# Padded value rows, later first weights, and value pooling as a product with 0/1 matrices on TensorE, in a kernel of pooled and banded attention with two gated MLP layers

## The chip, the cores and the metric

One core of one Trainium2 chip. The metric is the device time of one execution in microseconds (us), median of several runs.

## What is computed

The inputs q, k, v have shape 4 x 8 x 576 x 64 (batch, heads, tokens, head size). Attention is computed twice and added: once on tokens averaged in fours (144 of them), each result repeated four times, and once among neighbours less than four tokens apart. The result, laid out as 2304 tokens x 512, goes through two gated MLPs with 1536 inner columns.

```python
q_d = q.reshape(B, H, Sd, factor, D).mean(axis=3)     # the same for k_d, v_d; factor = 4
out_up = np.repeat(sm_attn(q_d, k_d, v_d), factor, axis=2)
mask = np.abs(pos[:, None] - pos[None, :]) < factor
attn = softmax(where(mask, scale * q @ k.T, -1e9))
x = out_up + attn @ v                                 # then to (tokens, 512)
x = (sigmoid(x @ w_gate) * (x @ w_val)) @ w_out       # first MLP
g = x @ w2_gate
x = (g * sigmoid(g) * (x @ w2_val)) @ w2_out          # second MLP
```

All is float32. In the MLPs a float32 value is split into a rounded high half and a low half, and three products of halves are added.

## The kernel before

**Units.** The attention has 16 units, one for each batch and pair of heads (4 x 4). The 128 partitions hold the two heads of a unit side by side. A unit has five blocks of 116 queries against windows of 122 keys: four "full" ones (`FULL = 4`) and a last one, called "rest" with the pooled part. q and k come transposed, 128 rows of 2 x 576 (`load_qk`, L187). The values come twice: as `v_win`, five windows of 122 rows (L191), and as `v_pool`, 72 rows of 2 x 4 x 128 (L190), where the four rows to be added lie side by side. Both raise the semaphore `v_in` of one of four slots (`AHEAD = 4`).

**Order of the work.** Each engine has its order written out, and semaphores tie them together. In the turn of the loop for unit u:

- TensorE (`unit`, L757): scores of unit u+1 in full blocks (L667 adds the mask, L673 the products), `weigh_full` of unit u-1 (L737), the rest of the transposes of u-1 (L716, L723), the rest of the scores of u+1 (L685, L688, L694), the full transposes of u (L707), `weigh_rest` of u-1 (L746, L752). The scores wait for the exponentials of unit u.
- ScalarE (`unit`, L403): copies the full transposes of u-1 (L380), the rest of the exponentials of u (L364, L371), copies the rest of the transposes of u-1 (L386, L388, L391), the full exponentials of u+1 (L354).
- VectorE (`unit`, L560): inverse sums of u (L522, L528) and the normalisation of its full part (L533, twice), the maxima of u+1 (`top_full`, L496) and `negate` (L515), which frees the exponentials of u+1; then the same for the rest (L533, L538, L503, L505), and of unit u-1 `copy_pooled` (L543) and `combine` (L554).
- POOL: `pool_v` (L309, L311, L313) and `pool_qk` (L296, L298, L300), three additions of four rows each, for values and for q and k.
- SP issues all loads and stores in one queue. Ahead of the loop it issues q/k and v of four units, and behind these the weight blocks 0 and 1 (`load_weights`, L248, L249). In the loop: q/k of unit u+4 once the scores of u are done, the store of unit u once it is combined (L201), v of unit u+4.

**Weights.** A block of the MLP weights (24 in all, 768 KB each) goes through one of two raw buffers. ScalarE copies the high half (`split_hi`, L397), POOL subtracts to get the low half (`split_lo`, L319; VectorE does block 1, L611). ScalarE does block 0 between its units 0 and 1 (L419). POOL does it behind the pooling of unit 14. A raw buffer is loaded again when its low half is done.

**From attention to MLP.** When the stores of the first batch are in, SP loads the first 512 tokens of x (`load_x`, L211). ScalarE makes the high half of x (L401), POOL the low half (L337). TensorE weaves the last two units with the first MLP block (`tile` with `start`, L840): `weigh_full` and `turn_rest` of unit 14, `turn_full` of unit 15, `weigh_rest` of 14, the high products (`first_high`, L791), `weigh_full` and `turn_rest` of unit 15, the low products (`first_low`, L801 and L802, which wait for the low half of x), `weigh_rest` of 15. From there on it is the MLP alone (L812 to L814, L831 to L833).

Of the kernel before, what the change touches and what calls it, by code (L numbers as in the profile page):

```python
# [15 lines left out]
POOLED = 4  # L16
# [20 lines left out]
QT = SD // 2  # L37

# [36 lines left out]
def build(nc, qk_t, v_win, v_pool, constants, weights, out):  # L75
    with ExitStack() as ctx:
# [23 lines left out]
        with ExitStack() as att:  # L100
# [4 lines left out]
            vw_in = ab("vw_in", [KB, AHEAD, BLOCKS, P])  # L105
            vp_in = ab("vp_in", [QT, AHEAD, 2, POOLED, P])
# [18 lines left out]
        ident = consts[:, 0:P]  # L125
        w_slot += [sb(f"w_slot{f}", [P, 2, 3, DC, P], F32R) for f in range(EARLY_W, FB)]
# [10 lines left out]
        v_step = sem("v_step")  # L137
# [40 lines left out]

        def pooled_scores(head):
            return ps[0:QT, SCORE_BANK[1][head], POOL_COL:POOL_COL + 2 * SD]  # L180

# [3 lines left out]
        def _(sp):  # L185
# [3 lines left out]
            def load_v(u, slot):  # L189
                sp.dma_start(vp_in[:, slot].rearrange("p a r d -> p (a r d)"), v_pool[u]).then_inc(v_in[slot], 16)  # L190
# [57 lines left out]
            load_weights(0)  # L248
            load_weights(1)  # L249
# [7 lines left out]

            for par in range(2):
                sp.wait_ge(x_stored[par], 16 * DC // 2)
# [28 lines left out]
        def _(pool):  # L288
# [13 lines left out]
            def pool_v(h, i, first=False):  # L302

                u, slot, rounds, par = AHEAD * h + i, i % AHEAD, h + i // AHEAD, i % 2
                v4 = vp_in[:, slot]
                pool.wait_ge(v_in[slot], 32 * (rounds + 1))
                if not first:
                    pool.wait_ge(combined, u - 1)
                nc.gpsimd.tensor_tensor(v_sum[:, par], v4[:, :, 0, :], v4[:, :, 1, :], ALU.add).then_inc(v_step, 1)  # L309
                pool.wait_ge(v_step, 2 * u + 1)  # L310
                nc.gpsimd.tensor_tensor(v_sum[:, par], v_sum[:, par], v4[:, :, 2, :], ALU.add).then_inc(v_step, 1)  # L311
                pool.wait_ge(v_step, 2 * u + 2)
                nc.gpsimd.tensor_tensor(v_sum[:, par], v_sum[:, par], v4[:, :, 3, :], ALU.add).then_inc(v_pooled, 1)  # L313

# [7 lines left out]
            pool_qk(0, 0)  # L322
            pool_qk(0, 1)
            for i in range(2):
                pool_v(0, i, first=True)
                pool_qk(0, i + 2)
            with pool.Fori(0, ROUNDS - 1) as h:
                for i in range(2, AHEAD + 2):
                    pool_v(h, i)
                    pool_qk(h, i + 2)  # L330
            pool_v(ROUNDS - 1, 2)
# [589 lines left out]
```

## Time and profile before

| | us |
|---|---|
| median of 3 runs | 1084.77 |
| lowest and highest of them | 1081.71, 1085.23 |
| the profiled execution | 1082.15 |
| its span (first to last instruction) | 1080.4 |
| TensorE busy | 1024.5 |
| VectorE, ScalarE, POOL busy | 360.0, 313.8, 172.4 |
| mean granted TensorE clock | 0.957 |

Times in the profile are from the span's start. "PE" is TensorE's products, "PEld" its weight loads, DVE is VectorE, ACT is ScalarE, SP is the engine that issues the DMAs and "SPq" its queue. A float32 product is recorded as two instructions. The granted clock is 1.00 for 2.4 GHz and 0.50 for 1.2 GHz; in a stretch with both the mean is shown. The DMA share is the mean busy share of the core's 16 DMA engines. Behind an instruction stands, in brackets, how long its engine was idle and whose work ended that.

### The profile page before, as it was taken

Reading aid. Unit: us, or ns where it says so; the run is one execution under the profiler, and the core shown is the slowest. Engines: PE = TensorE matmul, PEld = TensorE weight load, DVE = VectorE, ACT = ScalarE, POOL = GpSimd, SP = SyncE. Lnnn points to the kernel's source line nnn. Section 1 sums busy time; section 2 is a strip of 40 time slices with the busy share of each in tenths; the row PEclk is TensorE's granted clock in tenths of the full one; section 3 lists DMA queues with packets and bytes.
Section 4 is the critical chain, followed back from the end, with each engine's and each line's share of the span. In section 5 each row is a group of like instructions: output and inputs, shape, how many; then the busy total and the mean of one; then the engine's idle time right before and its main releaser. Section 6 shows DMA issues by size and latency. Waiting matters only on the chain.

```text
span 1080.4 us, 13963 instructions
## 1 busy us (share of the span) xinstructions
PE 1024.5 (95%) x5574; PEld 892.9 (83%) x5574; DVE 360.0 (33%) x620; ACT 313.8 (29%) x856; POOL 172.4 (16%) x127
## 2 busy tenths in 40 slices
PE   6288987999999999999999999999999999999998
PEld 4276765888888888889999988888888888999998
DVE  4099877211311131121131142233223222322322
ACT  3378666432211121121123341121112111211211
POOL 4055556543000000000004541000000000000000
PEclk7589787999999999999999999999999999999999
DMA  5344443530200020001032340002002000200000
GB/s 167 105 154 163 147 159 110 187 108 30 78 1 1 1 68 0 0 29 40 1 116 98 117 156 1 1 1 78 1 1 64 4 0 0 69 1 1 31 1 30
DMA packets 22186, 62.59 MB, mean 58 GB/s; under 512 B 1504, under 2 KB 5600, under 8 KB 22144
## 3 DMA queue, kind: packets, MB, share of 16 engines
q1 hardware_dynamic: 22144, 62.00, 17.1%
q8 instruction: 29, 0.48, 0.2%
q14 instruction: 13, 0.11, 0.0%
HBM read 47.84 MB, written 14.16 MB: 57 GB/s over the span
## 4 chain that ended last, share of the span: by engine, by line
PE 85%; DVE 5%; DMA 5%; SPq 2%; issue 1%; ACT 0%; DVEq 0%; ACTq 0%
PE ps L812 18%; PE ps L813 18%; PE ps L814 18%; PE ps L831 9%; PE ps L833 9%; PE ps L832 9%; DMA qk_in<-in_qk_t 3%; DMA w_raw<-in_weights 2%; DVE p_loc L533 1%; SPq L190 1%; DVE p_pool L538 1%; SPq L187 1%; PE ps L737 1%; DVE top L496 1%; PE ps L707 1%
## 5 line engine op out<-in xcount | busy, mean ns | idle before, releaser
L812 PE MATMUL ps<-x_hi,w_slot 128*128 128x512 f32 (+1 forms) x952 | 349.5, 367 | 1.8 <-DVE x_lo L585 1.8
L813 PE MATMUL ps<-x_lo,w_slot 128*128 128x512 f32 (+1 forms) x952 | 349.3, 367 | 0.0
L814 PE MATMUL ps<-x_hi,w_slot 128*128 128x512 f32 (+1 forms) x952 | 349.3, 367 | 0.0
L629 DVE TENSOR_TENSOR prod<-ps,sig 128x512 f32<-128x512 f32 (+1 forms) x120 | 76.6, 638 | 378.0 <-PE ps L814 357.4
L812 PEld LDWEIGHTS ps<-x_hi,w_slot 128*128 128x128 f32 x952 | 178.7, 188 | 24.6 <-DVE x_lo L585 2.2
L814 PEld LDWEIGHTS ps<-x_hi,w_slot 128*128 128x128 f32 x952 | 178.7, 188 | 22.1
L813 PEld LDWEIGHTS ps<-x_lo,w_slot 128*128 128x128 f32 x952 | 178.7, 188 | 22.1
L831 PE MATMUL ps<-h_hi,w_slot 128*128 128x512 f32 (+1 forms) x480 | 176.4, 367 | 0.0
L833 PE MATMUL ps<-h_hi,w_slot 128*128 128x512 f32 (+1 forms) x480 | 176.2, 367 | 0.0
L832 PE MATMUL ps<-h_lo,w_slot 128*128 128x512 f32 (+1 forms) x480 | 176.2, 367 | 0.0
L442 ACT ACTIVATE sig<-ps 128x512 f32<-128x512 f32 (+1 forms) x120 | 66.7, 556 | 356.4 <-PE ps L814 356.3
L452 ACT ACTIVATE h_hi<-prod 128x512 fp32r<-128x512 f32 (+1 forms) x120 | 70.9, 591 | 291.1 <-DVE prod L629 290.2
L319 POOL TENSOR_TENSOR w_slot<-w_raw,w_slot 128x1536 fp32r<-128x1536 f32 x23 | 80.8, 3515 | 383.2 <-ACT w_slot L397 383.2
L633 DVE TENSOR_TENSOR h_lo<-prod,h_hi 128x512 fp32r<-128x512 f32 (+1 forms) x120 | 78.4, 653 | 73.8 <-ACT h_hi L452 73.3
L623 DVE TENSOR_TENSOR sig<-ps,sig 128x512 f32<-128x512 f32 (+1 forms) x60 | 38.3, 638 | 189.2 <-ACT sig L442 189.2
L831 PEld LDWEIGHTS ps<-h_hi,w_slot 128*128 128x128 f32 x480 | 90.1, 188 | 11.7 <-DVE h_lo L633 0.2
L832 PEld LDWEIGHTS ps<-h_lo,w_slot 128*128 128x128 f32 x480 | 90.1, 188 | 11.2
L833 PEld LDWEIGHTS ps<-h_hi,w_slot 128*128 128x128 f32 x480 | 90.1, 188 | 11.2
L737 PE MATMUL ps<-pt_loc,vw_in 122*64 122x116 f32 x256 | 23.1, 343 | 28.4 <-ACT pt_loc L380 23.6
L354 ACT ACTIVATE p_loc<-ps,bias 116x122 f32<-116x122 f32 x128 | 44.2, 370 | 11.5 <-DVE bias L515 11.4
L737 PEld LDWEIGHTS ps<-pt_loc,vw_in 122*64 122x64 f32 x256 | 18.5, 184 | 31.6 <-issue 30.9
L397 ACT ACTIVATE w_slot<-w_raw 128x1536 fp32r<-128x1536 f32 x24 | 35.4, 1477 | 29.0 <-DMA w_raw<-in_weights 29.0
(76 smaller groups left out, 659.8 us busy)
## 6 DMA issues: line engine op xcount, KB each, us to landing
w_raw<-in_weights SPq DMA_DIRECT2D x24, 768.0 KB, 4.4
qk_in<-in_qk_t SPq DMA_DIRECT2D x16, 576.0 KB, 15.3
x_raw<-activations SPq DMA_DIRECT2D x6, 1024.0 KB, 6.9
vw_in<-in_v_win SPq DMA_DIRECT2D x16, 305.0 KB
vp_in<-in_v_pool SPq DMA_DIRECT2D x16, 288.0 KB
activations<-x_out SPq DMA_DIRECT2D x16, 288.0 KB, 8.1
activations<-y_out SPq DMA_DIRECT2D x3, 1024.0 KB, 5.1
x_raw<-activations SPq DMA_DIRECT2D x4, 768.0 KB, 6.7
```

The lines of the kernel that those rows point to most:

```text
L319: nc.gpsimd.tensor_tensor(slot[:, 1, :], w_raw[:, B % 2, :], slot[:, 0, :].bitcast(F32), ALU.subtract).then_inc(w_lo_done, 1)
L442: nc.scalar.activation(sig[:, 0:n], ps[:, GV_BANKS[f % 2][0], 0:n], ACT.Sigmoid).then_inc(sig_done, 1)
L452: nc.scalar.activation(h_hi[:, f % 2, 0:n], prod[:, f % 2, 0:n], ACT.Copy).then_inc(h_hi_done, 1)
L629: nc.vector.tensor_tensor(prod[:, f % 2, 0:n], value, sig[:, 0:n], ALU.mult).then_inc(prod_done, 1)
L633: nc.vector.tensor_tensor(h_lo[:, f % 2, 0:n], prod[:, f % 2, 0:n], h_hi[:, f % 2, 0:n].bitcast(F32), ALU.subtract).then_inc(h_lo_done, 1)
L737: last = nc.tensor.matmul(ps[HD * a:HD * (a + 1), OUT_BANK[0], QB * blk:QB * (blk + 1)], vw_in[:, slot, blk, HD * a:HD * (a + 1)], pt_loc[ ...
L812: nc.tensor.matmul(ps[:, bank, 0:n], w[:, 0, :], x_hi[:, c, 0:n], start=(c == 0), stop=False)
L813: nc.tensor.matmul(ps[:, bank, 0:n], w[:, 0, :], x_lo[:, c, 0:n], start=False, stop=False)
L814: last = nc.tensor.matmul(ps[:, bank, 0:n], w[:, 1, :], x_hi[:, c, 0:n], start=False, stop=(c == DC - 1))
L831: nc.tensor.matmul(dst, w[:, 0, :], h_hi[:, f % 2, 0:n], start=(f == 0), stop=False)
L832: nc.tensor.matmul(dst, w[:, 0, :], h_lo[:, f % 2, 0:n], start=False, stop=False)
L833: last = nc.tensor.matmul(dst, w[:, 1, :], h_hi[:, f % 2, 0:n], start=False, stop=(f == FB - 1))
```

## The change

- The value windows are laid out with 128 rows, of which the last six are zero and not used. The second layout of the values, `v_pool`, and its load are gone.
- The constants gain 6 x 72 columns: for each half of the pooled tokens and each of three windows a matrix of 0 and 1 that adds the four rows of a pooled token.
- `gather_v` on TensorE multiplies these with the windows of a unit, six float32 products (122 rows, 72 x 128), into columns 256 to 511 of the second output bank. It stands right ahead of `weigh_full` of the same unit, and waits for the window and for `combine` of the unit before.
- `take_v` on VectorE copies the result to `v_sum`, behind the normalisation of the full part of the next unit and ahead of `top_full`.
- `weigh_rest` waits for `v_pooled` before its first product and no more before its third.
- POOL's `pool_v` is gone.
- `load_weights(0)` and `(1)` go behind SP's loop. `split_hi(0)` goes behind ScalarE's unit 15, ahead of the high half of x. POOL's `split_lo(0)` stands behind the last `pool_qk`, ahead of the low half of x.

```diff
-            vw_in = ab("vw_in", [KB, AHEAD, BLOCKS, P])
-            vp_in = ab("vp_in", [QT, AHEAD, 2, POOLED, P])
+            vw_in = ab("vw_in", [V_ROWS, AHEAD, BLOCKS, P])
...
-            consts = ab("consts", [P, P + BLOCKS * KB])
+            consts = ab("consts", [P, P + BLOCKS * KB + 6 * QT])
...
             def load_v(u, slot):
-                sp.dma_start(vp_in[:, slot].rearrange("p a r d -> p (a r d)"), v_pool[u]).then_inc(v_in[slot], 16)
                 sp.dma_start(vw_in[:, slot].rearrange("p a d -> p (a d)"), v_win[u]).then_inc(v_in[slot], 16)
...
             load_v(AHEAD - 1, AHEAD - 1)
-            load_weights(0)
-            load_weights(1)
 
             with sp.Fori(0, BATCH - 1) as b:
...
                     load_v(u + AHEAD, c)
 
+            load_weights(0)
+            load_weights(1)
             for par in range(2):
...
             unit(0, 0, before=False)
-            split_hi(0)
             with act_e.Fori(0, UNITS // 2 - 1) as h:
...
             unit(u, 1, after=False)
+            split_hi(0)
             act_e.wait_ge(x_in, 16)
...
+            def take_v(u, par):
+                dve.wait_ge(v_gathered, u + 1)
+                if not isinstance(u, int) or u > 1:
+                    dve.wait_ge(weighed, 2 * (u - 1))
+                nc.vector.tensor_copy(v_sum[:, par].rearrange("p n d -> p (n d)"),
+                                      ps[0:QT, OUT_BANK[1], 256:256 + 2 * P]).then_inc(v_pooled, 1)
...
                 norm_local(u, FULL, LA, par)
+                if before:
+                    take_v(u - 1, pn)
                 if after:
                     top_full(n, pn)
...
+            def gather_v(h, i):
+                u, slot, rounds = AHEAD * h + i, i % AHEAD, h + i // AHEAD
+                pe.wait_ge(v_in[slot], 16 * (rounds + 1))
+                if not isinstance(u, int) or u > 0:
+                    pe.wait_ge(combined, u)
+                for n in range(2):
+                    for w, blk in enumerate(POOL_BLOCKS[n]):
+                        last = nc.tensor.matmul(gathered(n), gather[:, n, w, :], vw_in[0:KB, slot, blk, :],
+                                                start=(w == 0), stop=(w == 2))
+                last.then_inc(v_gathered, 1)
...
                 pe.wait_ge(pt_ready, 4 * (u + 1))
+                pe.wait_ge(v_pooled, u + 1)
...
-                pe.wait_ge(v_pooled, u + 1)
...
                 scores_full(h, i + 1)
                 if before:
+                    gather_v(h, i - 1)
                     weigh_full(h, i - 1)
...
                     u, h = UNITS - 1, ROUNDS - 1
+                    gather_v(h, AHEAD - 2)
                     weigh_full(h, AHEAD - 2)
...
                     first_high()
+                    gather_v(h, AHEAD - 1)
                     weigh_full(h, AHEAD - 1)
...
+    windows = np.zeros((UNITS, V_ROWS, BLOCKS * P), np.float32)
+    windows[:, :KB] = np.stack([by_unit[:, k0:k0 + KB, :] for k0 in K0], axis=2).reshape(UNITS, KB, BLOCKS * P)
```

## Rows read from the trace of the kernel before

**Rows 1.** Stretches: start:end, length, busy by engine (instructions), PEclk, DMA share, GB/s
```profile
23.79:46.90 23.11, 0.00 (x0) 0.03 (x1) 0.89 (x2) 2.62 (x6) 4.68 (x6) 0.50 0.42 137
...
46.90:55.46 8.56, 8.56 (x60) 7.09 (x60) 2.67 (x7) 7.53 (x39) 0.00 (x0) 0.50 0.01 3
55.46:164.12 108.66, 92.48 (x939) 73.94 (x937) 96.10 (x194) 80.27 (x391) 62.23 (x69) 0.84 0.48 158
105.31:117.95 12.64, 10.85 (x79) 8.92 (x79) 8.67 (x18) 8.28 (x39) 5.84 (x8) 0.59 0.51 173
142.51:155.70 13.19, 10.67 (x79) 8.74 (x79) 7.71 (x18) 8.09 (x38) 5.07 (x7) 0.61 0.51 166
164.12:177.04 12.92, 8.01 (x79) 6.41 (x79) 12.64 (x20) 8.69 (x42) 8.78 (x7) 0.81 0.32 123
...
188.34:1080.40 892.06, 887.23 (x4328) 784.88 (x4325) 228.70 (x359) 198.05 (x322) 79.24 (x25) 1.00 0.12 40
```

**Rows 2.** Who waited for whom, whole span: us in total, times, longest us
```profile
POOL qk_sum L296 <- DMA qk_in<-in_qk_t: 43.5, 13, 4.6
...
ACT w_slot L397 <- DMA w_raw<-in_weights: 29.0, 2, 24.1
```

**Rows 3.** Timeline, ScalarE: start us, length us, instruction, idle before it
```profile
44.28 1.49 ACT L397 ACTIVATE w_slot<-w_raw 128x1536 fp32r<-128x1536 f32 x1 [24.11 <-DMA w_raw<-in_weights]
```

**Rows 4.** Two stretches as in rows 1, then DMA issues: count, KB, us to landing
```profile
18.00:23.00 5.00, 4.45 (x26) 3.45 (x26) 4.90 (x9) 2.17 (x14) 3.24 (x4) 0.50 0.13 51
...
34.00:37.00 3.00, 0.00 (x0) 0.00 (x0) 0.00 (x0) 0.00 (x0) 0.00 (x0) 0.50 1.02 310
...
w_raw<-in_weights SPq DMA_DIRECT2D x24, 768.0 KB, 4.4
...
vw_in<-in_v_win SPq DMA_DIRECT2D x16, 305.0 KB
...
consts<-in_constants SPq DMA_DIRECT2D x1, 369.0 KB, 4.2
```

**Rows 5.** Timeline, TensorE, a turn at full clock
```profile
80.92 0.70 PE L667 MATMUL ps<-mask_r,ident_r 116*116 116x488 f32 x2 [0.84 <-ACT p_loc L354]
...
82.58 1.01 PE L737 MATMUL ps<-pt_loc,vw_in 122*64 122x116 f32 x16
...
83.78 0.67 PE L723 MATMUL ps<-consts,p_pool 72*72 72x72 f32 x8
```

**Rows 6.** Timeline, ScalarE and then TensorE, the same turn
```profile
84.53 0.52 ACT L391 ACTIVATE pt_pool<-ps 72x432 f32<-72x432 f32 x1
85.93 0.36 ACT L354 ACTIVATE p_loc<-ps,bias 116x122 f32<-116x122 f32 x1 [0.88 <-DVE bias L515]
...
88.85 0.70 PE L667 MATMUL ps<-mask_r,ident_r 116*116 116x488 f32 x2 [1.55 <-ACT p_loc L354]
```

**Rows 7.** Timeline, VectorE: start-up, then from one turn to the next
```profile
13.07 1.24 DVE L533 TENSOR_TENSOR p_loc<-p_loc,inv 116x488 f32<-116x488 f32 x2
...
80.96 0.29 DVE L543 COPY pooled_out<-ps 128x144 f32<-128x144 f32 x1
...
84.54 1.16 DVE L496 TENSOR_REDUCE top<-ps 116x8 f32<-116x976 f32 x1
...
89.61 0.78 DVE L522 SCALAR_TENSOR_TENSOR total_eps<-total,repeats 116x8 f32<-116x8 f32 x1
...
98.00 0.16 DVE L522 SCALAR_TENSOR_TENSOR total_eps<-total,repeats 116x8 f32<-116x8 f32 x1
```

**Rows 8.** Timeline, VectorE and POOL, last turn and tail
```profile
169.96 4.67 DVE L538 TENSOR_TENSOR p_pool<-p_pool,inv 72x576 f32<-72x576 f32 x1
...
170.59 3.43 POOL L319 TENSOR_TENSOR w_slot<-w_raw,w_slot 128x1536 fp32r<-128x1536 f32 x1
...
181.55 4.99 POOL L337 TENSOR_TENSOR x_lo<-x_raw,x_hi 128x512 fp32r<-128x512 f32 x4 [7.53 <-ACT x_hi L401]
...
185.32 2.83 DVE L611 TENSOR_TENSOR w_slot<-w_raw,w_slot 128x1536 fp32r<-128x1536 f32 x1 [0.41 <-ACT w_slot L397]
```

More of the change, by code:

```diff
@@ L37 @@
 QT = SD // 2
+V_ROWS = 128
+POOL_BLOCKS = ((0, 1, 2), (2, 3, 4))
+OWN = tuple(K0[1:]) + (SEQ,)
 FULL = BLOCKS - 1
@@ L72, in pooled_group, with build @@
     return 2 * head + half
-def build(nc, qk_t, v_win, v_pool, constants, weights, out):
+def build(nc, qk_t, v_win, constants, weights, out):
     with ExitStack() as ctx:
@@ L125, in build @@
         ident = consts[:, 0:P]
+        gather = consts[0:KB, P + BLOCKS * KB:].rearrange("p (n w m) -> p n w m", n=2, w=3)
         w_slot += [sb(f"w_slot{f}", [P, 2, 3, DC, P], F32R) for f in range(EARLY_W, FB)]
@@ L136, in build @@
         qk_pooled = sem("qk_pooled")
-        v_step = sem("v_step")
+        v_gathered = sem("v_gathered")
         v_pooled = sem("v_pooled")
@@ L177, in last_scores, with gathered @@
             return ps[0:QB, SCORE_BANK[1][head], LAST_COL:LAST_COL + KB]
+        def gathered(n):
+            return ps[0:QT, OUT_BANK[1], 256 + P * n:256 + P * (n + 1)]
         def pooled_scores(head):
@@ L300, in pool_qk @@
                 nc.gpsimd.tensor_tensor(qk_sum[:, par], qk_sum[:, par], four[:, :, :, 3], ALU.add).then_inc(qk_pooled, 1)
[L302 to L313, printed above, removed]
             def split_lo(B):
@@ L320, in split_lo @@
                                         ALU.subtract).then_inc(w_lo_done, 1)
-            pool_qk(0, 0)
-            pool_qk(0, 1)
             for i in range(2):
-                pool_v(0, i, first=True)
-                pool_qk(0, i + 2)
+                pool_qk(0, i)
             with pool.Fori(0, ROUNDS - 1) as h:
                 for i in range(2, AHEAD + 2):
-                    pool_v(h, i)
-                    pool_qk(h, i + 2)
-            pool_v(ROUNDS - 1, 2)
+                    pool_qk(h, i)
+            for i in range(2, AHEAD):
+                pool_qk(ROUNDS - 1, i)
             split_lo(0)
@@ L612, in _ @@
                                     ALU.subtract).then_inc(w_lo_done, 1)
+            take_v(UNITS - 1, 1)
             copy_pooled(UNITS - 1)
@@ L885, in lay_out @@
     by_unit = v.reshape(BATCH, DC, 2, SEQ, HD).transpose(0, 1, 3, 2, 4).reshape(UNITS, SEQ, P)
-    windows = np.stack([by_unit[:, k0:k0 + KB, :] for k0 in K0], axis=2).reshape(UNITS, KB, BLOCKS * P)
-    pooled = by_unit.reshape(UNITS, 2, QT, POOLED, P).transpose(0, 2, 1, 3, 4).reshape(UNITS, QT, 2 * POOLED * P)
+    windows = np.zeros((UNITS, V_ROWS, BLOCKS * P), np.float32)
+    windows[:, :KB] = np.stack([by_unit[:, k0:k0 + KB, :] for k0 in K0], axis=2).reshape(UNITS, KB, BLOCKS * P)
     row, col = np.arange(QB)[:, None], np.arange(KB)[None, :]
@@ L898, in lay_out @@
                         for g, x, o in zip(gates, values, outs)])
-    constants = np.zeros((P, P + BLOCKS * KB), np.float32)
+    gather = np.zeros((KB, 2, 3, QT), np.float32)
+    for n in range(2):
+        for w, blk in enumerate(POOL_BLOCKS[n]):
+            for key in range(KB):
+                token = K0[blk] + key
+                if token < OWN[blk] and token // (POOLED * QT) == n:
+                    gather[key, n, w, token // POOLED - QT * n] = 1.0
+    constants = np.zeros((P, P + BLOCKS * KB + 6 * QT), np.float32)
     constants[:, :P] = np.eye(P)
-    constants[:QB, P:] = mask.reshape(QB, -1)
+    constants[:QB, P:P + BLOCKS * KB] = mask.reshape(QB, -1)
+    constants[:KB, P + BLOCKS * KB:] = gather.reshape(KB, -1)
     return {
-        "qk_t": np.concatenate([per_unit(q), per_unit(k)], axis=2), "v_win": np.ascontiguousarray(windows),
-        "v_pool": np.ascontiguousarray(pooled), "constants": constants,
+        "qk_t": np.concatenate([per_unit(q), per_unit(k)], axis=2), "v_win": windows,
+        "constants": constants,
         "weights": np.ascontiguousarray(weights),
```

9 lines of the change are left out of this document (4 added, 5 removed).

## The prediction

> **What bounds the kernel now.** I read the stretches of the span by stage first. Nearly all of the time is the two MLP layers: 892.06 us in which TensorE is busy for 887.23 us at full clock [rows 1]. The change touches nothing there, so at most the 188.34 us ahead of it can move. In that part the reader is to see four things. A stretch of 23.11 us in which TensorE does nothing. Twelve turns of the attention loop (from the scores of unit 3 to those of unit 15) in 108.66 us, two of them of 12.64 and 13.19 us with a clock share near 0.6. A last turn of 12.92 us. And a tail of 11.3 us up to the low halves of the first MLP product.
>
> The waits say what stands behind these. ScalarE waited 29.0 us for weights, and POOL 43.5 us for q and k [rows 2]. The hole is one wait of ScalarE: its copy of the first weights ran at 44.28 us, after 24.11 us of waiting, and it stands in ScalarE's queue ahead of everything that unit 1 needs [rows 3].
>
> Why do 768 KB of weights take so long, when they usually land 4.4 us after issue? Between 18 and 23 us the DMA engines are busy for a share of 0.13 at 51 GB/s; between 34 and 37 us, with only 128-row tiles moving, the share is 1.02 at 310 GB/s [rows 4]. A share of 0.13 is two engines of sixteen. The load that can be in flight then is the value window of 122 rows, 305 KB, which takes some 6.1 us at 51 GB/s; four of them, and whatever is queued behind them on those two engines, make 24 us. In the loop the same two engines carry the window (305 KB) and their sixteenths of q/k (72 KB of 576) and the store (36 of 288), with some 48 KB of the pooled value: 461 KB, 9 us at that rate, a little more than a turn of compute. So q and k come late time after time, and twice a turn grows by over 4 us.
>
> **The turn of the loop.** I take the one at full clock from 80.92 us. TensorE starts the scores when the exponentials are done, starts weighing at 82.58 (1.66 us later), and ends the last transposes at 84.45 [rows 5]. ScalarE's copy of them ends at 85.05. The next eight exponentials start at 85.93, and TensorE starts again at 88.85, 2.92 us on [rows 6]. If nothing else were late, the turn through TensorE and ScalarE would be 85.05 − 80.92 + 2.92 = 7.05 us. VectorE is slower: from its reduction at 84.54 to the next unit's first step at 89.61 is 5.07 us with POOL mostly idle, two short steps take 0.42 us, the two normalisations of p_loc 1.24 us when POOL is idle, 6.7 us together; but the turn from 89.61 to 98.00 took 8.39 us, so 1.7 us come from running beside POOL's six additions [rows 7].
>
> **The change, part by part.**
>
> *Weights 0 and 1 later.* ScalarE no longer stands still between units 0 and 1. TensorE was done with the scores of unit 2 at about 23.3 us and began to weigh unit 0 at 46.90. It now begins after the gather (2.8 us at half clock, below) and about 0.6 us later for the larger constants (585 KB for 369 KB [rows 4], 216 KB at some 350 GB/s): 26.7. Gain 20.2 us. What is late next is TensorE itself, which stays at half clock there. The two weight DMAs go behind the last value load on SP's queue, ahead of the load of x and the stores of units 12 and 13. These have a full turn, some 8 us, against a few us; even the 7.7 us which the pair's issue took on crowded rings would do.
>
> *Value rows 122 to 128, and no second load.* Window loads (320 KB) go to all sixteen engines, about 1 us each; 16 loads of 288 KB are gone. The two long turns lose their excess over an ordinary 8.3 us: 4.3 + 4.9 = 9.2 us. POOL's 16 times three value additions go, hidden except for their effect on VectorE.
>
> *Gather on TensorE.* Six products a unit, each recorded as two instructions, 12 of 128 columns. The nearest row: 16 instructions of 116 columns in 1.01 us, two of them side by side each time, so eight places [rows 5]: 0.126 us a place, scaled to 128 columns 0.139, so 1.67 us for twelve. The lower end is the bare streaming, 2 × 128 columns at 2.4 GHz, 0.107 each, 1.28 us. I take 1.4, and twice that, 2.8, at half clock. It lies on the path: TensorE does it ahead of weighing and ahead of the transposes that ScalarE must copy before the next exponentials. The turn through TensorE and ScalarE becomes 7.05 + 1.4 = 8.45 us.
>
> *take_v on VectorE.* A copy of 144 columns from PSUM took 0.29 us [rows 7]; 256 columns make 0.43. It stands ahead of top_full of the next unit, with a wait for the gather. Behind that wait in VectorE's queue are top_full, negate and all of the rest half, and ScalarE waits for negate. The gather ends 1.66 + 1.4 + 0.1 = 3.2 us into the turn; take_v, top_full (1.16) and negate (0.17) bring it to 5.0, still before ScalarE is free at 5.5, so the wait is hidden by 0.5 us. VectorE's own sum is 6.7 + 0.43 = 7.1, plus half of the 1.7 us beside POOL (three additions instead of six): 8.0. With the whole 1.7 it is 8.9. So a turn is 8.45 us if TensorE and ScalarE bind and at most 8.9 if VectorE does. I take 8.6. The new wait of weigh_rest for v_pooled is 3 us early; the waits for combine and for the window, now at the gather, were at weigh_full, 1.4 us later, and VectorE's combine ends about a us into the turn, again just before.
>
> *The twelve turns.* The first, now at 35.3 us, was 8.77 us with the clock rising inside; the gather at half clock makes it 11.6. Eleven at 8.6 give 94.6. Together 106.2 against 108.66 [rows 1]: gain 2.5. The gather gives back most of what the DMA stalls cost.
>
> *The last turn.* VectorE's p_pool took 4.67 us instead of 0.75, because POOL split the first weights (3.43 us) beside it [rows 8]. That split is now later: gain 3.9. The Trainium skill, "SBUF — State Buffer" (the section on the shared port pair), says that a VectorE operation with two inputs in SBUF and a GpSimd operation shut each other out entirely; the trace agrees here, as p_pool ends 0.6 us after POOL's split.
>
> *The tail.* ScalarE now copies weights 0 (1.49 us) ahead of x; POOL splits them (3.43) and only then makes x_lo (4.99), for which the low products wait [rows 3, 8]. From the point where weigh_full of unit 14 began (177.04): gather 1.4, from weighing to the end of ScalarE's copy 2.47, then 1.49 + 3.43 + 4.99, in all 13.8 us where it was 11.3. Loss 2.5, and up to 5.3 if VectorE's split of weights 1 (2.83) holds POOL up. With TensorE at half clock there (0.61 now) up to 3.9 more. I take 4.
>
> **Sum.** 20.2 + 2.5 + 3.9 − 4 = 22.6. The profiled execution took 1082.15 us, its span 1080.4; 1082.15 − 22.6 = 1059.6, so 1060. The median of the three runs, 1084.77, lies 2.6 above that execution, within their spread of 3.5 us.
>
> **The rivals.**
>
> *A, the forecast*: 0.62, 1050 to 1070.
>
> *B, the clock is worse.* TensorE is busy for 92.48 of the 108.66 us [rows 1]; the gather fills its gaps, and the clock fell after a gap such as the 1.55 us ahead of 88.85 [rows 6], so fewer falls are likely. But at half clock a turn is TensorE alone: 8.56 us without the scores [rows 1], twice 1.66 for these, and 2.8, together 14.7. If a third of the turns are so, the mean is 10.6, twelve are 128 where I have 106, and the time is 1081, less the 3 us that the first turn has already in the sum: 1078. Chance 0.14.
>
> *C, the other side.* The clock never rises in the loop, since the gather parts the scores from the weighing and nothing is dense enough. Break-even is where the turns eat 20.1 us: a mean of 10.7 us a turn. At 14.7 the twelve are 176, 70 us more than I have, and the time 1130. For it: half clock lasted from 46.90 to 55.46 us and beyond, with TensorE busy throughout [rows 1]. Against: it did rise, and the loop had 0.84 on average [rows 1]. The Trainium skill, "TensorE: Matmul & The Clock Gate" (Part 4), holds that transposes don't count as busy for the full clock; by that rule the loop's transposes would help C. Chance 0.08.
>
> *D, it doesn't do what it says.* The slow loads are slow for another reason than 122 rows (their 2560-byte rows, say), and 128 rows don't spread. The windows then keep two engines busy 8 us a turn, just under compute; the hole is gone all the same. Some 1066. Chance 0.05. The Trainium skill, "DMA: Bandwidth & Descriptors" (why a DMA increments by 16), says that the engine count is the largest divisor of the row count up to 16: two for 122, sixteen for 128.
>
> *E, the stall moves to the MLP's start.* Weights 2 are issued when split 0 is done, now some 9 us into the tail, and ScalarE must copy them before its first sigmoid; the first stores of x and x of the next tile queue behind on SP. Landing in 4.4 us leaves 2 us of cover; on crowded rings, as at the start, it costs 5 to 12. Then 1065 to 1071. Chance 0.11.
>
> **Numbers.** The range reaches from all turns at 8.1 us (1052, and 2 for the tail) to case B: 1050 to 1080. What can be told from no change is 0.3%, 3.3 us. Faster 0.88 (A, D, E and most of B), same 0.04, slower 0.08.
>
> **What would show it.** The first 60 us without a hole in TensorE, weighing of unit 0 at 26 to 27 us. DMA share near 1 or near 0, not 0.13, and no wait of POOL for q/k. L667 starts 8.4 to 8.9 us apart, with clock share above 0.9 there. p_pool never above 1.3 us. x_lo later than TensorE by 1 to 4 us. An MLP of 892 us. Wrong would be turns over 10 us, by the clock or by take_v, or a new hole at the end.

## The result, and the profile after the change

The changed kernel takes 1054.0 us (median of four runs, 1052.1 to 1056.3) where the kernel before took 1085.0 on the same chip: a ratio of 0.971, 95% interval 0.967 to 0.975. The profiled execution took 1054.82 us, its span 1053.0 (before: 1082.15 and 1080.4). So 27.4 us are gone from the span; the forecast had 22.6.

The stages come first, cut where rows 1 cut them; the last row shows the stretch of rows 4 in which two DMA engines were busy. The columns are those of rows 1.

```profile
31.58:132.02 100.44, 94.12 (x1080) 76.54 (x1081) 88.48 (x205) 80.11 (x397) 29.39 (x34) 1.00 0.47 156
132.02:141.22 9.20, 7.84 (x90) 6.41 (x91) 7.71 (x21) 7.51 (x36) 0.00 (x0) 1.00 0.36 139
141.22:156.53 15.31, 11.11 (x104) 8.57 (x104) 6.77 (x13) 11.78 (x28) 9.95 (x6) 0.97 0.35 111
156.53:1053.00 896.47, 891.73 (x4324) 788.09 (x4324) 227.21 (x359) 195.09 (x318) 76.79 (x22) 0.99 0.12 39
18.00:23.00 5.00, 4.59 (x26) 3.22 (x24) 4.86 (x10) 5.00 (x27) 2.92 (x3) 0.50 0.01 2
```

Put against [rows 1], the span's 27.4 us come out as follows. "Start" is all that lies ahead of the scores of unit 3.

| stage | before | after | gained | forecast |
|---|---|---|---|---|
| start | 55.46 | 31.58 | 23.9 | 20.2 |
| twelve turns | 108.66 | 100.44 | 8.2 | 2.5 |
| last turn | 12.92 | 9.20 | 3.7 | 3.9 |
| tail | 11.30 | 15.31 | -4.0 | -4 |
| MLP | 892.06 | 896.47 | -4.4 | 0 |

Two rows of the waits (total, times, longest), of POOL and ScalarE, answer to [rows 2].

```profile
POOL qk_sum L301 <- DMA qk_in<-in_qk_t: 66.9, 13, 6.0
...
ACT w_slot L385 <- DMA w_raw<-in_weights: 4.0, 2, 3.4
```

And one of the DMA issues (count, KB, median us to landing) to [rows 4]:

```profile
qk_in<-in_qk_t SPq DMA_DIRECT2D x16, 576.0 KB, 4.3
```

and the same row of the kernel before:

```profile
qk_in<-in_qk_t SPq DMA_DIRECT2D x16, 576.0 KB, 15.3
```

ScalarE's 29.0 us of waiting for weights are down to 4.0. POOL's waiting for q and k has grown from 43.5 to 66.9 us although q/k now lands in 4.3 us where it took 15.3. This is a row to read with care. POOL has lost half of its work, so it stands ready as soon as a load is issued, and waits for the time that any load takes. No other engine is late for it.

The start and one warm turn, on TensorE:

```profile
23.81 2.59 PE L747 MATMUL ps<-vw_in,consts 122*72 122x128 f32 x12
26.33 1.02 PE L735 MATMUL ps<-pt_loc,vw_in 122*64 122x116 f32 x16
...
31.58 0.70 PE L665 MATMUL ps<-mask_r,ident_r 116*116 116x488 f32 x2 [0.53 <-ACT p_loc L342]
...
73.43 0.70 PE L665 MATMUL ps<-mask_r,ident_r 116*116 116x488 f32 x2 [0.53 <-ACT p_loc L342]
...
75.08 1.53 PE L747 MATMUL ps<-vw_in,consts 122*72 122x128 f32 x12
76.55 1.01 PE L735 MATMUL ps<-pt_loc,vw_in 122*64 122x116 f32 x16
77.74 0.67 PE L721 MATMUL ps<-consts,p_pool 72*72 72x72 f32 x8
...
81.80 0.70 PE L665 MATMUL ps<-mask_r,ident_r 116*116 116x488 f32 x2 [0.53 <-ACT p_loc L342]
```

And the other two engines in the same turn, VectorE first:

```profile
76.76 0.42 DVE L533 COPY v_sum<-ps 72x256 f32<-72x256 f32 x1 [0.98 <-PE ps L747]
77.10 1.16 DVE L484 TENSOR_REDUCE top<-ps 116x8 f32<-116x976 f32 x1
78.29 0.17 DVE L503 TENSOR_TENSOR bias<-top,neg_scale 116x8 f32<-116x8 f32 x1
...
78.07 0.36 ACT L374 ACTIVATE pt_loc<-ps 122x232 f32<-122x232 f32 x1 [1.69 <-PE ps L721]
...
78.91 0.36 ACT L342 ACTIVATE p_loc<-ps,bias 116x122 f32<-116x122 f32 x1
```

The turn is a chain through TensorE and ScalarE. The scores start at 73.43, the gather takes 1.47 us (75.08 to 76.55), weighing and transposes follow, ScalarE copies them, makes the exponentials from 78.91 on, and TensorE starts again at 81.80: 8.37 us. Every one of the twelve turns takes this long. VectorE waits 0.98 us for the gather and is still in time: its maxima are negated at 78.46, 0.45 us before ScalarE is free.

The last turn ends when VectorE has combined unit 13: TensorE stood 4.83 us for that before and stands 1.36 us now. Three rows of VectorE in this turn, the first from the kernel before:

```profile
165.28 2.21 DVE L533 TENSOR_TENSOR p_loc<-p_loc,inv 116x488 f32<-116x488 f32 x2
...
133.15 1.24 DVE L521 TENSOR_TENSOR p_loc<-p_loc,inv 116x488 f32<-116x488 f32 x2
135.33 0.42 DVE L533 COPY v_sum<-ps 72x256 f32<-72x256 f32 x1 [0.94 <-PE ps L747]
```

Last the tail: ScalarE, POOL, VectorE, then TensorE.

```profile
145.02 1.49 ACT L385 ACTIVATE w_slot<-w_raw 128x1536 fp32r<-128x1536 f32 x1
...
146.58 3.49 POOL L311 TENSOR_TENSOR w_slot<-w_raw,w_slot 128x1536 fp32r<-128x1536 f32 x1 [21.52 <-ACT w_slot L385]
150.02 6.46 POOL L326 TENSOR_TENSOR x_lo<-x_raw,x_hi 128x512 fp32r<-128x512 f32 x4
...
150.87 2.04 DVE L608 TENSOR_TENSOR w_slot<-w_raw,w_slot 128x1536 fp32r<-128x1536 f32 x1 [2.96 <-ACT w_slot L385]
...
156.53 0.79 PE L811 MATMUL ps<-x_lo,w_slot 128*128 128x512 f32 x1 [3.35 <-POOL x_lo L326]
157.13 0.63 PE L812 MATMUL ps<-x_hi,w_slot 128*128 128x512 f32 x1
...
162.62 0.40 PE L811 MATMUL ps<-x_lo,w_slot 128*128 128x512 f32 x1
```

POOL can begin its low half of the weights only at 146.58, makes the low half of x behind it, and that takes 6.46 us and not 4.99 [rows 8], as VectorE splits block 1 beside it. TensorE stands for 3.35 us. Then comes what was not forecast: the first products of the MLP run at half clock, 0.63 us each and 0.43 apart instead of 0.40 and 0.23. Two short stretches show it, the second of them 450 us later:

```profile
155.72:162.54 6.82, 6.01 (x14) 4.75 (x15) 0.00 (x0) 2.10 (x3) 4.18 (x2) 0.50 0.29 116
606.28:609.69 3.41, 3.41 (x9) 2.65 (x9) 1.58 (x3) 0.60 (x1) 0.00 (x0) 0.50 0.92 348
```

Some 14 products lose 0.2 us each in the first, 2.8 us; that leaves 1.6 us for the second, which at half clock for 3.41 us can cost 1.7. Together they are the MLP's 4.4. TensorE's idle time in the MLP has not grown (896.47 − 891.73 = 4.7 us, before 892.06 − 887.23 = 4.8).

### The profile page after: what moved, and what is told of

It reads as the page before. It is cut to its first block, busy times and chain, and to the rows that moved or that the text cites. A ratio compares the mean times of both kernels' runs of the same rounds, so it can differ in the third digit from the quotient of the medians.

```text
span 1053.0 us, 14289 instructions
## 1 busy us (share of the span) xinstructions
PE 1030.1 (98%) x5766; PEld 898.0 (85%) x5766; DVE 347.1 (33%) x636; ACT 311.2 (30%) x856; POOL 128.9 (12%) x79
## 4 chain that ended last, share of the span: by engine, by line
PE 92%; ACT 5%; POOL 1%; DVE 1%; issue 1%; DMA 0%; ACTq 0%; SPq 0%; DVEq 0%
PE ps L822 19%; PE ps L823 19%; PE ps L824 19%; PE ps L841 9%; PE ps L842 9%; PE ps L843 9%; ACT p_loc L342 4%; PE ps L747 2%; PE ps L671 2%; PE ps L735 1%; PE ps L665 1%; ACT pt_pool L379 1%; POOL x_lo L326 1%; PE ps L714 0%; DMA consts<-in_constants 0%
## 5 line engine op out<-in xcount | busy, mean ns | idle before, releaser
L342 ACT ACTIVATION_READ_ACCUMULATOR p_loc<-ps,bias 116x1 f32 x128 | 28.2, 220 | 0.0
L521 DVE TENSOR_TENSOR p_loc<-p_loc,inv 116x488 f32<-116x488 f32 (+1 forms) x48 | 27.4, 598 | 1.1
```

The lines of the kernel that those rows point to most:

```text
L342: last = nc.scalar.activation(p_loc[:, par, n, :], s[:, blk, :], ACT.Exp, bias=bias[:, par, n:n + 1], scale=SCALE, accum_out=total[:, par, ...
```

## The experiments

My theory after the result: (1) the hole at the start is gone for two reasons at once, later weights and loads that spread; (2) in the loop the DMA stalls are gone, and the turn is the chain through TensorE and ScalarE, with the gather in it at its full price; (3) the later weights cost the tail and the MLP's start what they no longer need to save. Rivals: that padding is what cured the loop, that VectorE and its copy set the turn, and that the tail is POOL's whatever one does. The "before" of all ratios is the kernel before, run on the same chip. The first four experiments ran on one chip (kernel before 1086.3 us), the other eight on another (1083.6 and 1084.0), and the changed kernel itself was timed once, beside 1085.0. Where one of the eight is held against the changed kernel, the ratios give a gain that is 1 to 2 us smaller than the medians do.

**Later weights alone**, on the kernel before:

```diff
-            load_weights(0)
-            load_weights(1)
             with sp.Fori(0, BATCH - 1) as b:
...
+            load_weights(0)
+            load_weights(1)
             for par in range(2):
...
             unit(0, 0, before=False)
-            split_hi(0)
...
             unit(u, 1, after=False)
+            split_hi(0)
```

> The kernel before with one part of the change: weights 0 and 1 loaded behind the loop and split behind unit 15. My theory (value windows of 122 rows hold two DMA engines, and this makes the first weights and then q and k late): the 23 us hole in TensorE near 24 us is gone, weighing of unit 0 starts at 25 us or earlier, but the DMA share stays at 0.13 for long stretches, POOL still waits over 35 us for q and k, and turns of 12 to 13 us stay in the loop. p_pool is never above 1.4 us. The tail grows by some 4 us. Time 1064 to 1070. Rival (the place of the weights is all there is to it, the row count does nothing): no turn over 9 us, time near 1054.

Measured: 1067.3 us, ratio 0.983 (0.981 to 0.986). Unit 0 is weighed at 23.3 us, so the hole is gone. But the twelve turns are now 119.25 us, and q/k lands 16.9 us after issue. The window of the twelve turns:

```profile
29.48:148.73 119.25, 98.84 (x937) 79.86 (x937) 93.66 (x191) 82.93 (x401) 65.00 (x72) 0.77 0.47 159
```

and a row of the waits:

```profile
PEld ps L673 <- DMA qk_in<-in_qk_t: 13.3, 8, 6.9
```

Here q and k are late for TensorE itself. One turn grows to 17.0 us, and four of the ten after it are 10.6 to 11.5. My reading is that the hole had been paying for something: while the compute engines stood still, the loads ran ahead of them. The experiment with both improvements and 122 rows, below, bears it out.

**Padding alone**, on the kernel before:

```diff
-            vw_in = ab("vw_in", [KB, AHEAD, BLOCKS, P])
+            vw_in = ab("vw_in", [P, AHEAD, BLOCKS, P])
...
+    windows = np.zeros((UNITS, P, BLOCKS * P), np.float32)
+    windows[:, :KB] = np.stack(...)
```

> The kernel before with one part of the change: value windows padded to 128 rows; the second value load, POOL's additions and the early weights stay. My theory: the window loads spread over 16 engines, all first loads are in by 18 us, so ScalarE's wait for weights falls from 24 us to under 4 us although they are not moved; no turn of 12 us; DMA share of 0.13 only gone where the window was the cause (the 72-row load may leave a share below 1). p_pool of 4.7 us in the last turn stays. Time 1050 to 1058. Rival (the hole is the weights' place in the queue, whatever the rows): the hole stays over 15 us and the time is 1070 or more.

Measured: 1061.3 us, 0.977 (0.974 to 0.980). ScalarE's wait for block 0 shrinks from 24.11 [rows 3] to 5.06 us, but does not go away, and TensorE's clock is at 0.50 behind it (24.0 to 41.1 us). The scores of unit 3 start at 37.53, 6.5 us later than with late weights as well (30.98, next), and that is more than the 3 us by which the time is above what I had expected. On ScalarE's timeline:

```profile
26.35 1.48 ACT L397 ACTIVATE w_slot<-w_raw 128x1536 fp32r<-128x1536 f32 x1 [5.06 <-DMA w_raw<-in_weights]
```

So padding cures most of the hole too: loads that spread let the weights land early. Its twelve turns take 105.61 us, about what they take with late weights as well (105.05, next), so with the second load in place it is padding that takes the stalls out of the loop.

**Both, with the values still pooled by POOL from a second load** (no gather; the two diffs above together).

> The kernel before with padding and late weights, but values still loaded twice and pooled on POOL: the change without its gather. My theory: the turn is set by VectorE beside POOL's six additions, 8.2 to 8.6 us, about the same as the 8.37 us with the gather, with some falls of TensorE's clock at the gaps; the gather neither gains nor costs much. Time 1050 to 1058. Rival (pooling on TensorE is what made the loop shorter): turns of 8.8 us or more, time 1060 or more.

Measured: 1055.0 us, 0.972 (0.969 to 0.976): not to be told from the whole change. The window of its twelve turns:

```profile
30.98:136.03 105.05, 87.57 (x936) 69.91 (x936) 100.53 (x190) 83.19 (x397) 64.74 (x72) 0.89 0.54 178
```

VectorE's normalisations in one of them:

```profile
75.73 2.16 DVE L533 TENSOR_TENSOR p_loc<-p_loc,inv 116x488 f32<-116x488 f32 x2
...
80.37 1.49 DVE L538 TENSOR_TENSOR p_pool<-p_pool,inv 72x576 f32<-72x576 f32 x1
```

VectorE is busy 100.53 of 105.05 us: here the turn, 8.75 us, is VectorE's, whose normalisations take 2.16 and 1.49 us beside POOL's six additions; they take 1.24 us when POOL is idle [rows 7] and 0.75 in the changed kernel. TensorE idles more, and its clock averages 0.89; one turn, wholly at half clock but for its end, takes 10.82 us. The gather brings the twelve turns from 105.05 to 100.44 us with the clock full all through. Of these 4.6 us it gives 2.8 back in the MLP (896.47 us against 893.65 here, by more half clock at its start and by the fall near 606 us), 0.6 at the start (31.58 against 30.98) and 0.3 between the loop and the MLP. What is left is 0.9 us, the difference of the two spans (1053.9 and 1053.0).

**The changed kernel with windows of 122 rows.**

```diff
-V_ROWS = 128
+V_ROWS = KB
```

> The changed kernel with value windows of 122 rows again. My theory: a window takes two engines for 6 us, with q/k and stores on the same two some 8.4 us a turn, as long as the turn itself; POOL waits for q and k, some turns grow by 1 to 4 us, DMA share 0.13 for long stretches. The head keeps its gain but for q/k of unit 3. Time 1057 to 1072. Rival (with the second load gone the DMA queue has room enough, the padding adds nothing): time 1054, all turns 8.37 us.

Measured: 1055.0 us, 0.972 (0.970 to 0.975). The theory that I had held likelier falls, and the rival stands: without the second load, and with the weights late, padding adds nothing. It is not that the loads spread anyway, as a stretch of the start shows, first with 122 rows and then in the changed kernel:

```profile
12.00:15.00 3.00, 2.08 (x12) 1.45 (x14) 1.61 (x4) 2.96 (x18) 0.00 (x0) 0.50 0.13 52
...
12.00:15.00 3.00, 1.63 (x6) 1.00 (x8) 2.38 (x6) 3.00 (x19) 1.74 (x2) 0.50 0.80 282
```

and the issue of q/k, with 122 rows:

```profile
qk_in<-in_qk_t SPq DMA_DIRECT2D x16, 576.0 KB, 12.1
```

The share is again 0.13, at 52 GB/s, and stays there until 23 us; with 128 rows it is 0.80 and all has landed by 15 us. q/k takes 12.1 us. But two engines now have to carry only the window, 305 KB, and their sixteenths of q/k and the store, 72 and 36 KB: 413 KB or 8.1 us at 52 GB/s (KB of 1024 bytes), just less than a turn of 8.37. In the kernel before it was 461 KB, 9.1 us, just more. The pace of the loads can be read off as well. POOL waits for each q/k load and then starts its additions, so the distance of these starts is the distance of the landings. In the kernel before, eight turns apart:

```profile
88.63 0.71 POOL L296 TENSOR_TENSOR qk_sum<-qk_in 128x288 f32<-128x288 f32 x1 [3.44 <-DMA qk_in<-in_qk_t]
...
164.93 0.72 POOL L296 TENSOR_TENSOR qk_sum<-qk_in 128x288 f32<-128x288 f32 x1 [3.79 <-DMA qk_in<-in_qk_t]
```

and here, nine turns apart:

```profile
54.51 0.71 POOL L301 TENSOR_TENSOR qk_sum<-qk_in 128x288 f32<-128x288 f32 x1 [5.64 <-DMA qk_in<-in_qk_t]
...
128.12 0.70 POOL L301 TENSOR_TENSOR qk_sum<-qk_in 128x288 f32<-128x288 f32 x1 [5.01 <-DMA qk_in<-in_qk_t]
```

That is a load every 9.5 us before and every 8.2 us here. The engine count goes by the rows, as the Trainium skill says ("DMA: Bandwidth & Descriptors", why a DMA increments by 16), and the two stretches, 0.13 against 0.80 from one constant, agree; whether it costs time hangs on what else the two engines have to do in a turn.

**The first weights early again**, in the changed kernel: loads ahead of the loop, `split_hi(0)` behind ScalarE's unit 0, and POOL's `split_lo(0)` behind its pooling of unit 3.

```diff
+            load_weights(0)
+            load_weights(1)
             with sp.Fori(0, BATCH - 1) as b:
...
-            for i in range(2):
+            for i in range(AHEAD):
                 pool_qk(0, i)
+            split_lo(0)
...
+            split_hi(0)
             with act_e.Fori(0, UNITS // 2 - 1) as h:
```

> The changed kernel with weights 0 and 1 loaded ahead of the loop again, the high half of block 0 made on ScalarE between units 0 and 1, and its low half on POOL behind the pooling of unit 3's q and k. My theory (with only one value load the weights land by 20 us, so the old place in the order costs nothing now, and what the late place costs is in the tail): no wait of ScalarE for weights over 1.5 us, weighing of unit 0 at 26 to 27 us as in the changed kernel; x_lo is started 4.9 us earlier, the low products of the first MLP block start 5 to 6 us earlier after the gather of unit 14 (9.5 instead of 15.3 us) and at full clock, 2 to 3 us more. Time 1044 to 1048. Rival (the weights have to be late: they still hold up ScalarE at the start, or POOL's 3.4 us beside VectorE costs as much as it saves): the head grows by 3 us or more, time 1051 or more.

Measured: 1045.7 us, 0.965 (0.964 to 0.967), 8 us better than the change by the medians (6.5 by the ratios), as expected. No hole (scores of unit 3 at 30.79), turns of 8.38, a tail of 10.43 us instead of 15.31, and an MLP of 892.05. The tail's window:

```profile
140.62:151.05 10.43, 10.08 (x105) 8.53 (x105) 6.54 (x12) 7.58 (x24) 5.01 (x4) 1.00 0.31 105
```

**Only the load and ScalarE's half early**, with POOL's half left where the change has it. This is the strict undoing of the move of the loads.

```diff
+            load_weights(0)
+            load_weights(1)
             with sp.Fori(0, BATCH - 1) as b:
...
+            split_hi(0)
             with act_e.Fori(0, UNITS // 2 - 1) as h:
```

> The changed kernel with weight blocks 0 and 1 loaded ahead of the loop and ScalarE's high half of block 0 made behind its unit 0, while POOL's low half of block 0 stays where the change has it, behind its last pooling of q and k. Theory: ScalarE has 1.5 us less in the tail, and POOL finds its high half ready, so that the 3.4 us of its low half run in the last turns beside VectorE instead of in the tail; one VectorE step there grows by 2 to 4 us, half of it seen. 1045 to 1050 us, no second of half clock at the MLP's start. Rival (the tail's loss is POOL's alone, or the early load brings the hole back at the start): 1052 to 1056 us.

Measured: 1049.4 us, 0.968 (0.966 to 0.970). The tail is clear (no idle of TensorE ahead of the low products), and most of the price is one collision, POOL's split beside VectorE's normalisation, 4.19 us instead of 1.24. POOL's timeline:

```profile
125.98 3.44 POOL L311 TENSOR_TENSOR w_slot<-w_raw,w_slot 128x1536 fp32r<-128x1536 f32 x1
```

and VectorE's:

```profile
126.33 4.19 DVE L521 TENSOR_TENSOR p_loc<-p_loc,inv 116x488 f32<-116x488 f32 x2
```

TensorE stood 2.30 us for it, and its clock was at 0.50 from 136.59 to 140.00, in the middle of the next gather. The two turns concerned are 1.8 and 1.6 us longer than in the changed kernel. Another 1.3 us lie at the start (scores of unit 3 at 32.87 for 31.58), where the first scores already took 3.00 us for 1.66; no run says why. By the medians, nearly 5 of the 8 us come from the early load and ScalarE's early half, and the other 3 to 4 from putting POOL's half where VectorE has time.

**The gather twice** (the same six products once more; the result is the same), in the changed kernel:

```diff
-                for n in range(2):
+                for n in (0, 1, 0, 1):
```

> The changed kernel with the gather of each unit done twice over, the same result. My theory (all of the gather lies on the path): every turn grows by the 1.46 us of a gather at full clock, to 9.8 us; with 12 turns and the tail some 20 to 23 us more, 1074 to 1078. Rival (the gather is hidden beside VectorE): turns below 9 us, time under 1064.

Measured: 1072.3 us, 0.989 (0.987 to 0.991). All turns 9.70 us, 1.33 more, with the gather at 2.77 (93.28 to 96.05). On TensorE's timeline:

```profile
93.28 2.84 PE L747 MATMUL ps<-vw_in,consts 122*72 122x128 f32 x24
```

A second gather costs all of its 1.3 us in every turn. It is a little cheaper than the first, which took 1.47, and that is part of why the time is 2 us under what I had expected.

**A third of the gather.** The pooling of values leaves out two of its three windows, one product for each half of the tokens instead of three, so its result is not the kernel's:

```diff
-                    for w, blk in enumerate(POOL_BLOCKS[n]):
+                    for w, blk in enumerate(POOL_BLOCKS[n][:1]):
...
-                                                start=(w == 0), stop=(w == 2))
+                                                start=True, stop=True)
```

> The changed kernel with one product instead of three for each half of the pooled values: two of the three windows are left out of the pooling of the values, so the gather is four instructions instead of twelve (0.49 us instead of 1.47). Theory (the chain through TensorE and ScalarE sets the turn, and each instruction of the gather is in it): turns of 7.4 us, VectorE close behind, 12 turns of 89 to 93 us, 1043 to 1047 us. Rival (the turn is VectorE's, with its copy of the gathered values): turns of 8.2 us or more, 1052 to 1055 us.

Measured: 1042.6 us, 0.962 (0.960 to 0.963). Most turns are 7.5 to 7.7 us. The window of the twelve:

```profile
30.66:124.06 93.40, 85.20 (x984) 67.37 (x985) 88.87 (x205) 80.78 (x397) 30.00 (x34) 0.98 0.49 165
```

The gather is on the path in this direction too, but 0.98 us less of it brings the mean turn from 8.37 to 7.78, 0.6 us. Two turns, of 8.43 and 9.07 us, hold the mean up: in the first VectorE's pair of normalisations takes 2.57 us beside POOL's additions, TensorE stands for 1.47 us, and the next turn begins at half clock. The other ten average 7.59 us, 0.8 less than 8.37. VectorE, busy 88.87 of 93.40 us, is next in line, as the theory has it, and a bit sooner.

**The gather off the path.** Nothing needs `v_sum` before `weigh_rest`, so the gather can go behind the transposes that ScalarE waits for, and the copy behind VectorE's `norm_pooled`:

```diff
                 if before:
-                    gather_v(h, i - 1)
                     weigh_full(h, i - 1)
                     turn_rest(h, i - 1)
+                    gather_v(h, i - 1)
```

> The changed kernel with the gather behind the rest of the transposes of the same unit, and take_v behind the normalisation of the pooled part. My theory (the turn is bound by scores, gather, weighing and transposes on TensorE, ScalarE's copy and eight exponentials, and the gather is 1.46 us of that; VectorE has 0.6 to 0.9 us to spare): turns of 7.8 to 8.1 us, bound by VectorE or by TensorE's own sum; time 1047 to 1051. Rival (TensorE's own work is the bound, wherever the gather stands): turns stay at 8.3 us or more, time 1053 to 1056.

Measured: 1043.5 us, 0.963 (0.961 to 0.965): 10 us under the change by the medians (9 by the ratios), and better than expected. The turns are 7.59 to 8.4, 7.77 on average. At the scores TensorE hardly waits for ScalarE's exponentials any more (at most 0.4 us, 2.2 in all twelve turns), and it is busy for 91.75 of the 93.25 us: the shortest turn, 7.59 us, is its own work for a unit. The tail keeps its 3.38 us of idle and its half clock.

**Both improvements together.**

> The changed kernel with both: weights 0 and 1 in their old place with the low half early on POOL, and the gather and take_v behind the transposes and the pooled normalisation. My theory: the two gains are in different stretches and add up, 7 to 9 us and 4 to 6 us: 1039 to 1044. Rival (the shorter turns lose the clock at TensorE's gaps, or the tail is bound elsewhere): 1046 or more.

Measured: 1039.6 us, 0.960 (0.958 to 0.962). This is, with the last version below, the best, some 14 us under the change (12 by the ratios); twelve turns of 93.25 us, of which TensorE is busy 91.62, and first low products at 143.23. The window of the twelve turns:

```profile
31.21:124.46 93.25, 91.62 (x1083) 76.42 (x1081) 88.23 (x206) 80.96 (x397) 29.78 (x35) 1.00 0.48 161
```

**Both, with windows of 122 rows** (`V_ROWS = KB`), since a turn of 7.59 us is now shorter than the two engines' 8.1:

> The kernel with the first weights early and the gather behind the transposes, but with value windows of 122 rows. Theory (a load of 122 rows goes to two of the sixteen engines, and these carry some 413 KB a unit at about 51 GB/s, 8.1 us): with turns of 7.59 us the two engines are now the slower side, so turns of 8.0 to 8.2 us on average (some longer, where q and k come late), 12 turns of 96 to 99 us instead of 93.25, and 1043 to 1048 us against 1039.6. Rival (four slots ahead of use hide it, or the two engines carry less than I reckon): turns of 7.59 us and 1038 to 1041 us, and then padding is worth nothing in this kernel in any order.

Measured: 1059.7 us, 0.978 (0.976 to 0.979): 20 us worse, where I had expected 4 to 8. Three rows tell why. The first is of ScalarE's timeline:

```profile
39.38 1.48 ACT L383 ACTIVATE w_slot<-w_raw 128x1536 fp32r<-128x1536 f32 x1 [17.99 <-DMA w_raw<-in_weights]
```

The others are windows, of six turns each:

```profile
50.24:95.78 45.54, 45.54 (x543) 38.16 (x541) 42.05 (x103) 40.20 (x197) 12.08 (x15) 1.00 0.43 150
95.78:144.60 48.82, 46.37 (x542) 38.32 (x540) 46.99 (x103) 40.72 (x199) 15.82 (x18) 1.00 0.42 149
```

The hole is back, 17.99 us of it, because the early weights stand behind 122-row loads again. I had left it out: it moves the scores of unit 3 from 31.21 to 50.24. The loop itself does what the two engines' sum says. q and k land every 8.2 us from first to last (POOL's starts go from 62.89 to 144.73 in ten turns). The first six turns, fed by slots that filled during the hole, are 7.59 us each (45.54 for six); the next six are 8.14 on average (48.82), against 8.1 worked out from 413 KB at 52 GB/s. TensorE does not wait for q and k itself there. What the trace shows is that POOL's additions, late by then, run beside VectorE's pair of normalisations, which takes 1.83 us in place of 1.24, and that VectorE is busy for 46.99 of the 48.82 us. That the lateness reaches the turn this way is my reading; no run tests it.

**Both, with the gather's 216 KB of constants in a load of their own** behind the first values:

```diff
-            sp.dma_start(consts[:], constants).then_inc(const_in, 16)
+            sp.dma_start(consts[:, 0:n], constants[:, 0:n]).then_inc(const_in, 16)
...
+            sp.dma_start(consts[:, n:], constants[:, n:]).then_inc(gather_in, 16)
```

> The kernel with the first weights early and the gather behind the transposes, and with the 216 KB of gather matrices in a load of their own behind the first value loads, so that the constants that the first scores wait for are 369 KB as before the change. Theory: the first scores start 0.6 to 0.8 us earlier, and TensorE is the chain from there on: 1038 to 1039.5 us against 1039.6. Rival (the start waits for q and k of the first unit as much as for the constants): no difference, within 0.3 us.

Measured: 1039.4 us, 0.959 (0.958 to 0.961). The number lies inside the expected range, but so does no change at all. The first scores do start 0.76 us earlier (6.42 for 7.18). They don't keep it, on TensorE's timeline:

```profile
30.59 0.64 PE L757 MATMUL ps<-pt_loc,vw_in 122*64 122x112 f32 x4 [3.03 <-DVE v_sum L534]
```

and on VectorE's:

```profile
28.63 1.48 DVE L527 TENSOR_TENSOR p_pool<-p_pool,inv 72x576 f32<-72x576 f32 x1
```

where the kernel with both improvements has

```profile
28.55 0.75 DVE L524 TENSOR_TENSOR p_pool<-p_pool,inv 72x576 f32<-72x576 f32 x1
```

The pair of normalisations takes 5.0 us beside POOL's split in both kernels. With the shift, and TensorE at full clock from 19.7 instead of 26.7 us, POOL's next additions begin at 26.71 instead of 29.59 and meet the rest of VectorE's normalisations too, so that its copy of the gathered values comes late. TensorE stands 3.03 us, and the clock is at 0.50 from 29.98 to 36.80. The twelve turns are 95.15 us. It is inconclusive for the start and instructive for the rest.

## Why the prediction was right, and where not

**The hole: right in its cause, short by 3.7 us.** Unit 0 is weighed at 26.33 us, 26.7 was forecast. What was wrong is "TensorE itself, which stays at half clock there": the clock rose at 26.0 us, so that from this weighing to the scores of unit 3 it took 5.25 us and not 8.56 [rows 1]. The 3.3 us of difference and 0.4 for the earlier weighing are the 3.7.

**The twelve turns: the term was mis-sized, 8.2 for 2.5.** The first turn, put at 11.6 at half clock, was 8.37 like the rest, for the same reason (3.2 us), and eleven at 8.37 rather than 8.6 are the other 2.5. I had 8.45 for the chain through TensorE and ScalarE and took 8.6 for fear of VectorE; the chain alone is it. The gather is 1.47 us against 1.4; the one at the start took 2.52 against 2.8, but the clock rose 0.3 us before its end. One wholly at half clock, with only the load and ScalarE's half early, took 2.76 (136.83 to 139.59), so the 2.8 was right. Doubling it and cutting it to a third both show that it is in the path, and VectorE's cover of 0.5 us was 0.45.

**That padding cures the turns' stalls: wrong as put.** "The two long turns lose their excess" was set down to loads that spread. That holds for the kernel before, where padding alone brings the twelve turns to 105.61 us. In the changed kernel the stalls are gone with 122 rows as well, because the second load, and with it the pooled value's 48 KB on the two engines, is gone and a turn is long enough: a load every 8.2 us, where it was 9.5. My own sum had both numbers, 9 us before and, in case D, 8 us after, "just under compute". From that, case D should have cost nothing in the loop, and I still put it at 1066 us; a kernel whose loads don't spread measures 1055.0.

**The last turn: 3.7 for 3.9, but with luck.** The term had p_pool alone (4.67 us, now 0.75). It left out that the other normalisations get shorter too without POOL's value additions (2.21 to 1.24 us for the pair, 0.71 to 0.41 for the next, 1.3 us), and that VectorE now waits for the gather and copies it (0.94 and 0.42 us, 1.4). The two nearly cancel.

**The tail: right**, 4.0 for 4. It was VectorE's split of block 1 beside POOL that brought the term from 2.5 to 4 (x_lo 6.46 us for 4.99), as I had allowed.

**"MLP unchanged": wrong by 4.4 us.** I weighed half clock in the tail as something that comes from before it. It came from the tail's own idle: TensorE stood from 153.18 to 156.53, and the clock fell inside of that, at 155.72. 2.8 us lie there. Without the tail's idle (early weights) the MLP is 892.05.

**The rivals.** B and C fall with a clock of 1.00 from 26.0 to 155.7 us, with the transposes in every turn. D falls by the share of 0.13 at 122 rows against 0.80 at 128. Of E there is a trace, one wait of 3.35 us of ScalarE for a later block, ended at 174.57; the MLP lost nothing beside the two falls of the clock. "No wait of POOL for q/k" was a bad sign to name: the wait is there, longer than before, and means nothing. The sum came out 4.8 us short (3.7 and 5.7 too low in two terms, 4.4 and 0.2 too high in two). That it lies so near is partly luck: the terms that were too low miss 9.4 us, and the MLP's loss, which the sum did not have, takes back nearly half.

## What to carry to other kernels

- When a change bundles several edits, each may cure the same shortage. Here later weights were worth 18 us alone, padding 25, both together 30 (by the ratios), and the rest of the change about 1. Measure them one by one before keeping the ones that have a price: the later weights cost 6.5 to 8 us once the other edits were in.
- Sum up what the most loaded DMA engine must carry in a turn and hold it against the turn. Here nothing showed below it, and above it q and k came late; a faster loop moves the border: at 8.37 us a turn 8.2 us of loads were free, at 7.59 they set the pace.
- Work added to the busiest engine belongs behind the instruction that the next engine waits for. Moving the same gather behind the transposes brought the mean turn from 8.37 to 7.77 us.

## What the runs showed that I had not expected

- The price of an idle stretch goes on after it, in work that was not touched: 3.35 us of idle at the end of the tail cost another 2.8 us in the MLP. In the version with both improvements, without that idle, the clock stayed full at the MLP's start.
- TensorE's clock fell for 3.41 us near 606 us in the changed kernel, soon after an idle of 1.77 us between the two MLPs (ended at 605.08). The same idle, 1.79 us, is in the kernel before (634.04) and in the version with early weights (596.78), with no fall behind it. It costs some 1.6 us where it happens, in eight of the thirteen changed kernels profiled. What decides it stays open.
- A stall can be a buffer. The hole of 24 us let the loads run ahead, and taking it away without more bandwidth (later weights alone) gave back 10.6 us in the loop (119.25 against 108.66). With 7.59 us turns and 122 rows, six turns behind such a hole ran at 7.59 us and the six after them at 8.14.
